# Loads of a pair by kind, an earlier second scaling, and a prologue in halves and thirds

## The edit

The plan gives pairs after the first an earlier second `prod`, `inv` and `scale` (lags 10, 9, 8 in place of 9, 8, 7), and the first planned pair its scores at lag 5 in place of 6. From unit 4 on the loads of a pair are issued as alpha of both, q and k of both, v of both. In the prologue, alpha of unit 0 is loaded in two halves by two queues and scanned in two halves; the order of stages on TensorE and of splits on ScalarE is another; the turned outputs of unit 1 go to three banks and are split in thirds, each of which the first product waits for by itself; the state's update, the slopes and the first activations stand ahead of VectorE's weight split.

```diff
@@ plan and prologue order
-PIECES = ((("prod", 13), ("inv", 12), ("scale", 11)), (("prod", 9), ("inv", 8), ("scale", 7)))
+PIECES = ((("prod", 13), ("inv", 12), ("scale", 11)), (("prod", 10), ("inv", 9), ("scale", 8)))
 FIRST_PIECES = ((("prod", 12), ("inv", 11), ("scale", 10)), (("prod", 9), ("inv", 8), ("scale", 7)))
+LAGS = (("scores", 6), ("keys", 4), ("mix", 2), ("turn", 0))
+FIRST_LAGS = (("scores", 5), ("keys", 4), ("mix", 2), ("turn", 0))
 for _p in range(1, UNITS // 2):
     _turn = 12 + 8 * (_p - 1)
-    SCORED_AT[_turn - 6] = _p
+    _lags, _pieces = (FIRST_LAGS, FIRST_PIECES) if _p == 1 else (LAGS, PIECES)
+    SCORED_AT[_turn - _lags[0][1]] = _p
...
-FIRST_PLAN = [("keys", 0), ("scores", 0), ("keys", 1), ("scores", 1), ("outputs", 0), ("sums", 0), ("outputs", 1),
-              ("turn", 0), ("sums", 1), ("turn", 1)]
+FIRST_PLAN = [("keys", 0), ("scores", 0), ("sums", 0), ("keys", 1), ("scores", 1), ("outputs", 0), ("outputs", 1),
+              ("turn", 0), ("turn", 1), ("sums", 1)]
 WARM = 24
-FILL = {("scores", 0): 5, ("turn", 1): 4}
+FILL = {("sums", 0): 4, ("sums", 1): 1}
@@ load queue (SyncE)
-            load_alpha(0)
+            half = PAIRS // 2
+            sp.dma_start(by_pair(alpha_sb[0:ROWS, 0, 0:SCAN])[:, 0:half, 1:SEG], decays[0][:, 0:half]).then_inc(first_half_loaded, 16)
...
-            for u in range(4, UNITS):
-                load_alpha(u)
-                load_qk(u)
-                load_v(u)
+            for u in range(4, UNITS, 2):
+                for load in (load_alpha, load_qk, load_v):
+                    load(u)
+                    load(u + 1)
@@ ScalarE
+                if u == 1:                                                    # in turn_hi
+                    for m in range(KT):
+                        nc.scalar.activation(x_hi[:, 0, m, CHUNK:2 * CHUNK], turn_of_second(m),
+                                             ACT.Copy).then_inc(x_hi_done if m == KT - 1 else x_first_hi, 1)
+                    return
...
+            act.dma_start(by_pair(alpha_sb[0:ROWS, 0, 0:SCAN])[:, half:, 1:SEG], decays[0][:, half:]).then_inc(alpha_loaded[0], 16)
             copy_k(0)
             split_w(0)
             split_w(1)
+            copy_k(1)
             split_w(2)
+            split_w(3)
             copy_outputs(0)
-            copy_k(1)
             copy_outputs(1)
             turn_hi(0)
             turn_hi(1)
-            split_w(3)
             split_w(4)
-            for s in range(AHEAD):
-                relu_of(s)
+            relu_of(0)
+            hidden_hi(0)
+            relu_of(1)
             split_w(5)
@@ VectorE
+                begin = 0                                                     # in running_product
+                if u == 0:
+                    begin = SCAN // 2
+                    dve.wait_ge(first_half_loaded, 16)
+                    nc.vector.tensor_tensor_scan(prod[0:ROWS, 0:begin], al[:, 0:begin], starts[0:ROWS, 0:begin], 0.0,
+                                                 ALU.mult, ALU.add).then_inc(first_half_done, 1)
...
+                if u == 1:                                                    # in turn_lo
+                    for m in range(KT):
+                        if m < KT - 1:
+                            dve.wait_ge(x_first_hi, m + 1)
+                        else:
+                            dve.wait_ge(x_hi_done, 2)
+                        nc.vector.tensor_tensor(x_lo[:, 0, m, CHUNK:2 * CHUNK], turn_of_second(m),
+                                                x_hi[:, 0, m, CHUNK:2 * CHUNK].bitcast(F32),
+                                                ALU.subtract).then_inc(x_lo_done if m == KT - 1 else x_first_lo, 1)
+                    return
...
+            dve.wait_ge(slopes_loaded, 16)
+            nc.vector.tensor_scalar(slopes[:], slopes[:], -1.0, 1.0, ALU.mult, ALU.add).then_inc(slopes_set, 1)
             update_state(0)
             turn_lo(0)
             turn_lo(1)
             update_state(1)
-            dve.wait_ge(slopes_loaded, 16)
-            nc.vector.tensor_scalar(slopes[:], slopes[:], -1.0, 1.0, ALU.mult, ALU.add).then_inc(slopes_set, 1)
             dve.wait_ge(slopes_set, 1)
-            split_w(EARLY)
             for s in range(AHEAD):
                 activate(s)
+            split_w(EARLY)
@@ TensorE, first_product
-                if f == 0 and n < N1:
+                if s == 0:
+                    pe.wait_ge(x_lo_done, 1)
+                elif f == 0 and n < N1:
                     pe.wait_ge(x_lo_done, STARTS[n] + SIZES[n])
...
+                if s == 1:
+                    pe.wait_ge(state_done, 2)
+                for k in range(KT):
+                    if s == 0 and k < KT - 1:
+                        pe.wait_ge(x_first_hi, k + 1)
+                        pe.wait_ge(x_first_lo, k + 1)
+                    elif s == 0:
+                        pe.wait_ge(x_lo_done, 2)
...
```

More of the change, by code:

```diff
@@ L45 @@
 SCORED_AT = {}
-PIECES = ((("prod", 13), ("inv", 12), ("scale", 11)), (("prod", 9), ("inv", 8), ("scale", 7)))
+PIECES = ((("prod", 13), ("inv", 12), ("scale", 11)), (("prod", 10), ("inv", 9), ("scale", 8)))
 FIRST_PIECES = ((("prod", 12), ("inv", 11), ("scale", 10)), (("prod", 9), ("inv", 8), ("scale", 7)))
+LAGS = (("scores", 6), ("keys", 4), ("mix", 2), ("turn", 0))
+FIRST_LAGS = (("scores", 5), ("keys", 4), ("mix", 2), ("turn", 0))
 for _p in range(1, UNITS // 2):
     _turn = 12 + 8 * (_p - 1)
-    SCORED_AT[_turn - 6] = _p
+    _lags, _pieces = (FIRST_LAGS, FIRST_PIECES) if _p == 1 else (LAGS, PIECES)
+    SCORED_AT[_turn - _lags[0][1]] = _p
     for _i in range(2):
-        for _stage, _lag in (("scores", 6), ("keys", 4), ("mix", 2), ("turn", 0)) + (FIRST_PIECES if _p == 1 else PIECES)[_i]:
+        for _stage, _lag in _lags + _pieces[_i]:
             PLAN.setdefault(_turn - _lag, []).append((_stage, 2 * _p + _i))
 ORDER = ("turn", "scores", "keys", "prod", "inv", "scale", "mix")
-FIRST_PLAN = [("keys", 0), ("scores", 0), ("keys", 1), ("scores", 1), ("outputs", 0), ("sums", 0), ("outputs", 1),
-              ("turn", 0), ("sums", 1), ("turn", 1)]
+FIRST_PLAN = [("keys", 0), ("scores", 0), ("sums", 0), ("keys", 1), ("scores", 1), ("outputs", 0), ("outputs", 1),
+              ("turn", 0), ("turn", 1), ("sums", 1)]
 WARM = 24
-FILL = {("scores", 0): 5, ("turn", 1): 4}
+FILL = {("sums", 0): 4, ("sums", 1): 1}
 def plan_of(step):
@@ L128, in build_program @@
         t_ps = ctx.enter_context(nc.psum_tensor("t_ps", [P, 512], F32))
+        first_half_loaded = sem("first_half_loaded")
+        first_half_done = sem("first_half_done")
+        x_first_hi = sem("x_first_hi")
+        x_first_lo = sem("x_first_lo")
         alpha_loaded = [sem(f"alpha_loaded{i}") for i in range(2)]
@@ L240, in sums_of_pair @@
             half = PAIRS * HD
-            bank, at = ((a_ps, y_ps)[u][1], 0) if u < 2 else (t_ps, half * (u % 2))
+            bank, at = ((h_ps, y_ps)[u][1], 0) if u < 2 else (t_ps, half * (u % 2))
             return bank[:, at:at + half].rearrange("p (h d) -> p h d", h=PAIRS)
@@ L264, in turn_bank, with turn_of_second @@
             return (t_ps, y_ps[2])[u] if u < 2 else a_ps[u % 2]
+        def turn_of_second(m):
+            return ((y_ps[2], a_ps[0], a_ps[1])[m])[:, 0:P]
         def att_of(u):
@@ L369, in keep_last @@
             def keep_last(u):
+                pool.wait_ge(first_half_done, 1)
                 pool.wait_ge(prod_done, u + 1)
@@ L500, in _ @@
                     s = FT * n + f
-                    if s == 0:
-                        hidden_hi(0)
                     if f == 0 and n >= 1:
@@ L540, in running_product @@
                 ge(dve, last_kept, u)
-                nc.vector.tensor_tensor_scan(prod[0:ROWS], al[:, 0:SCAN], starts[0:ROWS], 0.0,
+                nc.vector.tensor_tensor_scan(prod[0:ROWS, begin:], al[:, begin:SCAN], starts[0:ROWS, begin:], 0.0,
                                              ALU.mult, ALU.add).then_inc(prod_done, 1)
@@ L545, in inverse @@
                 al = alpha_sb[0:ROWS, u % 2]
+                dve.wait_ge(first_half_done, 1)
                 dve.wait_ge(prod_done, u + 1)
@@ L748, in sum_state @@
                 vs, sums = v_of(u), sums_of_pair(u)
+                pe.wait_ge(v_loaded[u % 2], 16 * load_count(u))
                 pe.wait_ge(k_tok_done, states_before(u) + 1)
@@ L761, in turn_outputs @@
                 for m in range(KT):
-                    last = nc.tensor.transpose(turn_bank(u)[:, m * P:(m + 1) * P], o[:, m * P:(m + 1) * P], ident[:])
+                    to = turn_of_second(m) if u == 1 else turn_bank(u)[:, m * P:(m + 1) * P]
+                    last = nc.tensor.transpose(to, o[:, m * P:(m + 1) * P], ident[:])
                 last.then_inc(o_turned, 1)
@@ L816, in first_product @@
                     pe.wait_ge(masked, 4 * SCORED_AT[s - AHEAD] + 1)
-                terms = [(slice(k * P, (k + 1) * P), x_hi[:, n % 2, k, 0:w_], x_lo[:, n % 2, k, 0:w_], k == 0, k == KT - 1)
```

(7 more changed lines are left out.)

## What the kernel has to compute

```python
for t in range(S):                      # q, k, v, alpha: (4, 8, 768, 48)
    state = alpha[:, :, t, :, None] * state + np.einsum('bhd,bhe->bhde', k[:, :, t], v[:, :, t])
    y[:, :, t] = np.einsum('bhd,bhde->bhe', q[:, :, t], state)
x = y.transpose(0, 2, 1, 3).reshape(3072, 384)

h = x @ w_in                            # 384 x 2048
x = (np.maximum(h, 0.0) + alpha_moe * np.minimum(h, 0.0)) @ w_out     # 2048 x 384

h = x @ w2_in
g = np.where(h >= 1, h, np.where(h <= -1, 0.0, (h + 1) ** 2 / 4))
return g @ w2_out
```

## The kernel as it stood

| | |
|---|---|
| median of 3 runs | 905.75 us (905.34 to 906.53) |
| profiled execution, time / span | 906.43 us / 904.7 us |
| TensorE matmul busy | 891.3 us (99%) |
| VectorE / ScalarE / GpSimd busy | 442.2 / 299.5 / 303.6 us |
| data moved | 39.44 MB, mean 44 GB/s |

### One profiled run, no edit

One profiled execution on the slowest core, in us unless ns is written; L12 is line 12 of the kernel. 1 busy time (PEld: TensorE's weight loads), 2 busy tenths in 40 slices (PEclk: granted clock), 3 DMA queues, 4 the chain that ended last, 5 costly groups with the idle time before them and its releaser, 6 DMA issues.

```text
span 904.7 us, 14267 instructions
## 1 busy us (share of the span) xinstructions
PE 891.3 (99%) x5754; PEld 756.3 (84%) x5754; DVE 442.2 (49%) x614; ACT 299.5 (33%) x561; POOL 303.6 (34%) x267
## 2 busy tenths in 40 slices
PE   8899999999999999999999999999999999999998
PEld 8799988888888888888888888888888888888886
DVE  7987775555646555561245633333333333333332
ACT  4453333223233222322344532332232332332222
POOL 4333332323322232222334343243343343252332
PEclk9999999999999999999999999999999999999999
DMA  9532123021130203012023100100100100100101
GB/s 285 183 80 58 38 66 80 2 78 49 32 80 0 80 1 80 3 47 70 1 71 105 36 1 1 36 1 0 36 1 1 35 1 1 36 1 0 36 1 35
DMA packets 31984, 39.44 MB, mean 44 GB/s; under 512 B 2096, under 2 KB 25136, under 8 KB 31920
## 3 DMA queue, kind: packets, MB, share of 16 engines
q1 hardware_dynamic: 31920, 38.55, 14.9%
HBM read 33.82 MB, written 4.72 MB: 43 GB/s over the span
## 4 chain that ended last, share of the span: by engine, by line
PE 90%; issue 5%; POOL 3%; DMA 1%; ACT 0%; DVE 0%; POOLq 0%; SPq 0%; ACTq 0%
PE y_ps L796 14%; PE y_ps L797 14%; PE y_ps L798 14%; PE h_ps L796 10%; PE h_ps L798 9%; PE h_ps L797 9%; PE a_ps L797 3%; PE a_ps L796 3%; PE a_ps L798 3%; POOL g_lo L379 2%; PE a_ps L741 2%; PE t_ps L797 1%; PE t_ps L796 1%; PE t_ps L798 1%; PE a_ps L733 1%
## 5 line engine op out<-in xcount | busy, mean ns | idle before, releaser
L379 POOL TENSOR_TENSOR g_lo<-g,g_hi 128x512 fp32r<-128x512 f32 (+1 forms) x208 | 255.4, 1228 | 581.9 <-ACT g_hi L466 581.9
L796 PE MATMUL y_ps<-g_lo,w_hi 128*128 128x512 f32 (+1 forms) x624 | 233.0, 373 | 1.0 <-POOL g_lo L379 0.9
L797 PE MATMUL y_ps<-g_hi,w_hi 128*128 128x512 f32 (+1 forms) x624 | 232.5, 373 | 0.0
L798 PE MATMUL y_ps<-g_hi,w_lo 128*128 128x512 f32 (+1 forms) x624 | 232.5, 373 | 0.0
L459 ACT ACTIVATE g<-h_ps 128x512 f32<-128x512 f32 (+1 forms) x151 | 83.5, 553 | 360.7 <-PE h_ps L798 355.7
L614 DVE SCALAR_TENSOR_TENSOR g<-g 128x512 f32<-128x512 f32 x96 | 66.5, 692 | 227.6 <-ACT g L459 227.6
L796 PE MATMUL h_ps<-x_lo,w_hi 128*128 128x512 f32 (+1 forms) x453 | 170.5, 376 | 1.9 <-ACT w_hi L420 1.6
L798 PE MATMUL h_ps<-x_hi,w_lo 128*128 128x512 f32 (+1 forms) x453 | 166.5, 368 | 0.0
L797 PE MATMUL h_ps<-x_hi,w_hi 128*128 128x512 f32 (+1 forms) x453 | 166.4, 367 | 0.0
L796 PEld LDWEIGHTS y_ps<-g_lo,w_hi 128*128 128x128 f32 x624 | 117.5, 188 | 22.3 <-issue 1.3
L797 PEld LDWEIGHTS y_ps<-g_hi,w_hi 128*128 128x128 f32 x624 | 117.5, 188 | 20.7
(11 more groups left out here) (101 smaller groups left out, 814.6 us busy)
## 6 DMA issues: line engine op xcount, KB each, us to landing
qk_sb<-qk SPq DMA_DIRECT2D x24, 448.0 KB, 6.0
y_all<-w SPq DMA_DIRECT2D x16, 384.0 KB, 11.2
alpha_sb<-decays SPq DMA_DIRECT2D x24, 224.0 KB, 4.8
v_sb<-v SPq DMA_DIRECT2D x24, 192.0 KB, 4.1
y<-y_all SPq DMA_DIRECT2D x18, 256.0 KB, 2.8
qk_sb<-w SPq DMA_DIRECT2D x8, 384.0 KB, 3.0
alpha_sb<-w SPq DMA_DIRECT2D x4, 384.0 KB, 3.2
att<-w SPq DMA_DIRECT2D x4, 384.0 KB, 2.9
```

Of the source, the lines that this page charges most:

```text
L379: nc.gpsimd.tensor_tensor(g_lo[:, s % G_RING, 0:w_], g32[:, s % G32_RING, 0:w_], g_hi[:, s % G_RING, 0:w_].bitcast(F32), ALU.subtract).the ...
L796: nc.tensor.matmul(out_, wh, lo, start=start, stop=False)
L797: nc.tensor.matmul(out_, wh, hi, start=False, stop=False)
L798: last = nc.tensor.matmul(out_, wl, hi, start=False, stop=stop)
```

## Measured

Change in run time: -0.76%.

The kernel after the change took 899.65 us (median of 4 runs, 898.78 to 899.94); the one before, beside it, took 906.14 us (median of 4, 905.34 to 907.86). The ratio is 0.9924 with a 95% interval of 0.9909 to 0.9939, so by the ratio it is 6.9 us faster, with 5.5 to 8.2 us as the interval; the medians themselves lie 6.5 us apart. The profiled execution of after took 899.91 us with a span of 898.2 us.

What follows compares the result with a forecast made beforehand. TensorE was taken to bound the kernel, busy 891.3 of 904.7 us, with VectorE setting the pace where the change acts. Terms 0.4 + 2.16 + 1.2 + 2.3 = 6.1 us, from 905.75 to 899.7 us, range 897.8 to 902.3.

Steps and rivals of the forecast that it cites:

- The step of products put into the hole: First planned pair: scores one step later put 18 matmuls into TensorE's 2.67 us wait for the scaling, 2.16 us.
- The clock: After the first pair's hole: clock 0.68 for 5.4 us loses 1.7 us against full speed, 1.2 us of it regained.
- The prologue: Start of the kernel: of all the savings there, only 0.4 us reaches the point where the pair's scaling is ready.
- The later pairs: Two later waits for the scaling, 2.4 us: loads by kind let the second unit's product run one step sooner, 2.3 us.
- The prediction's way to the other side: TensorE waits in many steps, the clock falls longer early on, later loads collide: 907.8 us; chance of slower 0.03.

## Looking back

### Why the prediction was right, and where its terms were not

The prediction took four terms, 6.1 us in sum, off 905.75 us and said 899.7; 899.65 was measured, 6.9 us (5.5 to 8.2) under the kernel before, whose median beside it was 906.14. What it said of the mechanism holds: the wait, the slow clock behind it, and the loads that let the later scan move. That the sum fits so closely is luck, because two terms were too large, by 2.4 us together, and two too small, by 1.3 to 3.4.

**Main cause.** From about 30 us up to the scores of units 2 and 3, the first pair that the plan covers, VectorE sets the pace (busy 9.97 of 10 us). Ahead of the first planned pair's scores TensorE stood 2.67 us for VectorE's scaling of q and k, and behind that wait its granted clock fell to 1.2 GHz (0.50 from 42 to 43 us). Making these scores one step later, alone, took the kernel from 906.97 to 902.92 us, 4.2 us with an interval of 3.0 to 5.3, the largest part of the 6.9 us of the whole change. By the traces, with the clock's usual cost, some 3.4 of these 4.2 us are the clock and 0.6 us the filled hole, as worked out below.

**The step of products put into the hole was oversized.** The prediction gave it 2.16 us, the whole of 18 matmuls. Counted in VectorE's timeline from the scaling of q of the first planned pair to the next pair's first mask, with the slow clock's loss taken off, the stretch shrank from 28.3 us (30.05 less 1.7 and 31.58 less 3.4, so 28.35 and 28.2) to 27.7, only 0.6 us. TensorE did its step sooner, but VectorE was busy 9.97 of 10 us in both windows from 30 to 50 us, and TensorE then waited 0.2 and 0.8 us for it around the scores. Idle time of the engine that waits isn't time to be won; only idle time of the engine that it waits for is. VectorE had 1.56 us of it from 40 to 50 us in the first profile and 0.03 with the scores later, and that difference holds the clock's share too.

**The clock was undersized, which made up for it.** The prediction counted 1.2 us of 1.7 as regained, from one profile. With the long wait gone the clock from 40 to 50 us was 1.00 in all four kernels that had the later scores, so all of it came back: 1.7 us by one profile of the kernel before (0.83 over 10 us), 3.4 by the other (0.66 over 10 us). The larger is the usual: averaged over a run, the granted clock was 0.995 or 0.996 in fourteen of fifteen runs of the kernel before, as in the profile that lost 3.4 us (0.996), and 0.998 in the profile that lost 1.7. It wasn't VectorE being full that brought the low clock: with the scores later VectorE was busy 9.97 of 10 us from 40 to 50 us and the clock 1.00. Behind the same 2.67 us wait the cost of the clock came out in two sizes. The Trainium skill, page "TensorE: Matmul & The Clock Gate", section "What's actually happening", says that the clock gate's observation runs freely and that the moment of a transition therefore varies with where the work falls in it; the two sizes agree with this, though no run here shows that this is their cause.

**The prologue was undersized.** The prediction let 0.4 us of it reach the scaling of q and k, because VectorE has the same work up to there. The work is the same, but VectorE did not only work: in the kernel before it waited 1.03 us for the third activation's input, the end of a chain that began with its own weight split put ahead of the first activation. With the prologue alone changed the scan of unit 2 to the scaling of unit 3 took 15.62 in place of 16.82 us. Perhaps 0.4 us more came ahead of that scan, which is within the scatter. With the prologue alone the kernel took 904.07 us, 2.9 us less, with an interval of 1.8 to 4.1, and the 1.6 us of the traces lies just below it. The clock can account for the rest: averaged over a run it was 0.997 or 0.998 in four of these five runs (the fifth, at 0.995, took 905.25 us), so the wait, still 2.67 us, usually cost some 1.7 us less than in the kernel before; 1.6 and 1.7 make 3.3 us, an estimate inside the interval. Why the clock cost less there isn't shown. What single parts of the prologue are worth was not tried.

Part of that chain is one engine in another's way: VectorE's weight split took 1.72 us beside GpSimd's split and 0.95 us when GpSimd's had ended, and GpSimd's first low part took 1.52 us beside VectorE's scan and 0.74 us free of it. The Trainium skill, page "SBUF — State Buffer", section "Who interferes with whom", says that a VectorE instruction with two inputs in SBUF contends with a GpSimd instruction that reads SBUF, over a shared port pair that is an exclusive lock; the trace agrees, with 0.77 and 0.78 us of difference.

**The later pairs were oversized.** The prediction took 2.3 us from the two later waits of 2.4 us in the first profile. One of them, 1.16 us, was no property of the schedule: a second profile of the unchanged kernel doesn't have it, nor do three others with the old plan for these pairs, and it followed a load issue of 1.70 us in place of 0.57. What the edit brings is 1.07 us up to the next pair's mask and 0.2 us in each of two more stretches; with the edit taken out of the kernel after, the time rose by 1.7 us, to 901.38. The two later stretches are 25.14 or 25.15 us each time with the edit, and 25.36 to 26.38 without it, where late loads lengthened three of them. Whether the edit would also absorb a late load isn't shown, because neither trace with it has one.

**The mechanism for it was right.** Loads by kind are what lets the earlier scan start: with the scan early and the loads in the old order the kernel took 923.62 us, VectorE waiting 79.8 us for alpha in ten waits.

**Why single gains don't add.** Alone the three edits measured 4.2, 2.9 and 2.0 us, 9.1 together, against 6.9 for all. Each interval is about 1.1 us wide to either side, so this excess is not clear of noise. One overlap is likely: the prologue alone already got back some 1.7 us of the clock, which the later scores get back in any case. By the stretches of the traces the terms are about 0.4 and 1.2 for the prologue, 0.6 and 1.7 to 3.4 (usually 3.4) for the scores, 1.5 for the later pairs: 5.4 to 7.1 us, in line with the measured 6.9.

The prediction's way to the other side, a clock that sags over many small waits for 907.8 us, didn't come: in the kernel after, waits of 0.16 to 0.24 us in each step left it at 1.00.

### What to carry to other kernels

When engine A waits for engine B, bound the gain by B's idle time in that stretch, and look for what B itself waits for; moving A's work into its own hole brought 0.6 us here besides the clock. A wait on TensorE can cost more than itself: behind 2.67 us the slow clock cost another 1.7 to 3.4, and that cost varied from run to run. The granted clock averaged over each run shows which cost is usual, where one profile can't. Before a later wait is put into a sum, ask whether a slow load issue stands behind it, and when a consumer is moved ahead, follow its load through the queue: what stands in front of it may wait for the very step that the consumer moved into.

### What the hardware showed

The same 2.67 us wait of TensorE was followed by a low clock that cost 1.7 us in two profiles (the kernel before, the prologue alone) and 3.0 and 3.4 us in two others (the later pairs' edit alone, the kernel before again). In the kernel after, steps of TensorE with a wait of 0.16 us in each half, from 33 to 39 us, kept the clock at 1.00.

An issue of the load queue usually takes 0.57 us for alpha and 0.61 for q and k, but one of alpha took 1.70 us and one of q and k 1.66 us, in two profiles of the same kernel.
